# Six more places for the last weights, held in buffers of split values, and slot products in two passes

## The diff under test

- `prefetch` gets six more DMAs behind the w2 units: units 3, 5, 6, 8, 9 and 10 of w2 are copied from the input in DRAM to six tensors `spare` in DRAM, 1 MB each. SP waits for their end (`spare_in`) ahead of its fourth w1 piece.
- `x_hi` and `x_lo` of a parity now lie in one tile `x_split` of 8 KB a partition. `PLACES` gets six more entries of the kind "tiles": the two `x_split`, both `w1_hi` and both `w1_lo`. Each is used once, by the load of the unit that has a spare copy, and waits for `h_made`: 256 (last block begun) for one `x_split`, 286 for `w1_hi[0]` and `w1_lo[0]`, 288 for `w1_hi[1]`, `w1_lo[1]` and the other `x_split`. The 13 old places are used again in turn for loads 19 to 47. There are 19 places.
- Five of the loads (0 to 4: three in `xraw`, one in `x_split`, the early ring place) are issued between w1 pieces of the last block (behind pieces 262, 266, 270, 274, 282 of 0 to 287).
- All 16 loads of s_w1 come ahead of the 16 of s_w2. PE does the first product of all experts, each followed by the turn of the expert before, and then all second products; each second product counts its two halves separately in `so_made`, so that a half releases its place.

```diff
+SPARE_UNITS = [3, 5, 6, 8, 9, 10]
...
-        x_hi = [sb(f"x_hi{i}", [P, DK, BT], F32R) for i in range(2)]
-        x_lo = [sb(f"x_lo{i}", [P, DK, BT], F32R) for i in range(2)]
+        x_split = [sb(f"x_split{i}", [P, 2, DK, BT], F32R) for i in range(2)]
...
+        PLACES = [("x", rows_of_x(i), NB) for i in range(3)] \
+            + [("tiles", split_place(x_split[(NB - 2) % 2][:, :, :, :].rearrange("p a k n -> p (a k n)")).rearrange("p (k n) -> p k n", k=DK), LAST)] \
+            + [("slots", four(i), last_user(i)) for i in EARLY_RING] \
+            + [("tiles", split_place(w[0][:, :, :]), TILES - BLOCKS[NB - 1]) for w in (w1_hi, w1_lo)] \
+            + [("raw", w1_raw[:, 0:4, :], W1_PIECES - 1)] \
+            + [("tiles", split_place(w[1][:, :, :]), TILES) for w in (w1_hi, w1_lo)] \
+            + [("tiles", split_place(x_split[(NB - 1) % 2][:, :, :, :].rearrange("p a k n -> p (a k n)")).rearrange("p (k n) -> p k n", k=DK), TILES)] \
+            + [("slots", four(i), last_user(i)) for i in LATE_RING]
...
+                if k < N_PLACES:
+                    kind, _, count = PLACES[k]
+                    if kind == "x":
+                        sp.wait_ge(x_low, count)
+                    elif kind == "tiles":
+                        sp.wait_ge(h_made, count)
+                        rows = spare[k]
+                    elif kind == "slots":
+                        sp.wait_ge(g_made, count)
+                    else:
+                        sp.wait_ge(w_low, count)
...
+            sp.wait_ge(spare_in, 16 * len(spare))
+            EARLY_AT = [PIECES * UNITS * (NB - 1) + n for n in (6, 10, 14, 18, 26)]
+            for p in range(RAWS, W1_PIECES):
+                load_w1(p)
+                if p in EARLY_AT:
+                    load_tail(EARLY_AT.index(p))
+            for k in range(len(EARLY_AT), LOADS):
                 load_tail(k)
...
+            for e in range(E):
+                first_product(e)
+                if e >= 1:
+                    turn_parts(e - 1)
+            turn_parts(E - 1)
+            for e in range(E):
+                for n in range(2):
+                    second_product(e, n)
             pe.wait_ge(so_kept, 1)
...
-            act.wait_ge(so_made, E)
+            act.wait_ge(so_made, 2 * E)
...
+        spare = {u: nc.dram_tensor(f"spare{u}", (P, FB, DM), F32).ap() for u in SPARE_UNITS}
...
+            for u in SPARE_UNITS:
+                sp.dma_start(spare[u], w2_u[u // HALVES, u % HALVES, :, :, :]).then_inc(spare_in, 16)
```

More of the change, by code:

```diff
@@ L538, in tokens_of, with mixtures @@
     return out
-def mixtures(nc, w1, w2, s_w1, s_w2, out, ident, xraw, wring, gate, phi_sb, gate_made, phi_in, w2_in, ring, pv, shared):
+def mixtures(nc, w1, w2, s_w1, s_w2, out, ident, xraw, wring, gate, phi_sb, gate_made, phi_in, w2_in, ring, pv, shared, spare, spare_in):
     BLOCKS = [2] * (TT // 2)
@@ L628, in mixtures @@
         misc = shared
+        x_hi = [x[:, 0, :, :] for x in x_split]
+        x_lo = [x[:, 1, :, :] for x in x_split]
         x_flat = xraw[:, :, :].rearrange("p a s -> p (a s)")
@@ L728, in last_user @@
             return max(QUADS * place_of(n)[0] + place_of(n)[1] // COLS + 1 for n in tiles)
-        RING_PLACES = sorted([i for i in range(0, 36, 4)], key=last_user)
+        RING_PLACES = sorted([i for i in range(0, 4 * (SLOTS_H // 4), 4)], key=last_user)
         EARLY_RING = [i for i in RING_PLACES if last_user(i) <= G_ALL - QUADS]
         LATE_RING = [i for i in RING_PLACES if last_user(i) > G_ALL - QUADS]
-        PLACES = [rows_of_x(i) for i in range(3)] + [four(i) for i in EARLY_RING] + [w1_raw[:, 0:4, :]] + [four(i) for i in LATE_RING]
+        W1_PIECES = PIECES * UNITS * NB
@@ L734, in mixtures @@
         N_PLACES = len(PLACES)
-        N_EARLY = 3 + len(EARLY_RING)
+        N_EARLY = 4 + len(EARLY_RING)
         LOADS = UNITS + 4 * E
         tail_in = [sem(f"tail_in{i}") for i in range(N_PLACES)]
-        def tail(k):
-            return PLACES[k % N_PLACES], tail_in[k % N_PLACES], 16 * (k // N_PLACES + 1)
+        place_of_load, load_count, last_load = list(range(N_PLACES)), [1] * N_PLACES, [None] * N_PLACES
+        again = [i for i in range(N_PLACES) if PLACES[i][0] != "tiles"]
+        for k in range(N_PLACES, LOADS):
+            i = again[(k - N_PLACES) % len(again)]
+            last_load.append(max(m for m in range(k) if place_of_load[m] == i))
+            place_of_load.append(i)
+            load_count.append(load_count[last_load[k]] + 1)
@@ L771, in _ @@
                 load_w2(u)
-            for p in range(RAWS, PIECES * UNITS * NB):
-                load_w1(p)
             def load_tail(k):
@@ L778, in load_tail @@
                     rows = w2_u[k // HALVES, k % HALVES, :, :, :]
-                else:
[L780 to L794, removed]
+                elif k < UNITS + 2 * E:
+                    rows = s_w1_u[(k - UNITS) // 2, (k - UNITS) % 2, :, :, :]
+                else:
+                    rows = s_w2_u[(k - UNITS - 2 * E) // 2, (k - UNITS) % 2, :, :, :]
@@ new lines, in load_tail @@
+                if k < N_PLACES:
[9 more added lines that the diff above has]
+                        sp.wait_ge(w_low, count)
+                else:
+                    was = last_load[k]
@@ L801, in _ @@
+                sp.dma_start(place, rows).then_inc(arrived, 16)
+            sp.wait_ge(spare_in, 16 * len(spare))
[5 more added lines that the diff above has]
+            for k in range(len(EARLY_AT), LOADS):
                 load_tail(k)
@@ L1030, in first_product @@
                 for n in range(2):
-                    weights, arrived, count = tail(UNITS + 4 * e + n)
+                    weights, arrived, count = tail(first_load(e, n))
                     pe.wait_ge(arrived, count)
@@ L1037, in first_product, with turn_parts @@
                     last.then_inc(part_made, 1)
-            first_product(0)
-            for e in range(E):
+            def turn_parts(e):
                 for n in range(2):
@@ L1048, in _, with second_product @@
                 last.then_inc(h2_made, 1)
-                if e + 1 < E:
-                    first_product(e + 1)
+            def second_product(e, n):
+                weights, arrived, count = tail(second_load(e, n))
+                pe.wait_ge(arrived, count)
                 pe.wait_ge(h2_kept, e + 1)
[L1052 to L1058, removed]
-                last.then_inc(so_made, 1)
+                for j in range(FB):
+                    last = pe.matmul(g_ps[j * SLOTS:(j + 1) * SLOTS, :], h2[:, e * HB + n * FB + j, :], weights[:, j, :],
+                                     start=(e == 0 and n == 0), stop=(e == E - 1 and n == 1))
+                last.then_inc(so_made, 1)
+            for e in range(E):
[6 more added lines that the diff above has]
+                    second_product(e, n)
             pe.wait_ge(so_kept, 1)
```

17 lines of the change are left out of this document (13 added, 4 removed).

## The program it belongs to

```python
# 1. attention: q, k, v are (4, 8, 1152, 64); queries are pooled by two
q_pool = q.reshape(B, H, S // 2, 2, D).mean(axis=3)
attn = softmax(q_pool @ k.T / sqrt(D))
x = (attn @ v) as (2304, 512)
# 2. mixture of 8 experts over all 2304 tokens, F = 1024
P = exp(x @ w_gate - max)           # then 8 rounds of row and column scaling
x2 = sum over e of P[:, e] * (relu(x @ w1[e]) @ w2[e])
# 3. soft mixture: 8 experts x 4 slots = 32 slots, with weights of its own
logits = x2 @ phi                   # (2304, 32)
d, c = softmax over tokens, softmax over slots
slot_in = d.T @ x2                  # (32, 512)
slot_out[e] = relu(slot_in[e] @ s_w1[e]) @ s_w2[e]
out = c @ slot_out                  # (2304, 512)
```

## The kernel as it stood

| | us |
|---|---|
| time, median of 3 runs (1849.67 to 1853.55) | 1850.42 |
| time of the profiled execution | 1851.95 |
| its span | 1850.1 |
| PE busy / share of the span | 1792.9 / 97% |
| DVE busy | 1014.4 |
| ACT busy | 779.7 |
| POOL busy | 427.6 |

### Profiler output for the unedited kernel

How to read it: one execution, slowest core, us unless ns; L and a number is a source line. 1 busy time by engine, 2 the same in 40 slices (tenths; PEclk the granted TensorE clock), 3 DMA queues, 4 the chain that set the end, 5 groups by cost and what they waited for, 6 DMA issues and landing times.

```text
span 1850.1 us, 30964 instructions
## 1 busy us (share of the span) xinstructions
PE 1792.9 (97%) x12845; PEld 1288.5 (70%) x12845; DVE 1014.4 (55%) x1280; ACT 779.7 (42%) x1145; POOL 427.6 (23%) x319
## 2 busy tenths in 40 slices
PE   6999999999999999999999999999999999998778
PEld 5777777777766777777777777777777777776223
DVE  5677676766754455555555555555555555554001
ACT  2444444444446544444444444444444444443001
POOL 3778777787770000000000000000000000000000
PEclk8999999999999999999999999999999999999668
DMA  9122131231007444444444444444444444445997
GB/s 244 40 64 54 40 78 40 49 68 40 27 1 251 139 157 149 137 137 137 137 148 137 137 143 132 147 138 136 150 136 138 147 136 143 132 138 205 387 386 270
DMA packets 178427, 253.28 MB, mean 137 GB/s; under 512 B 46960, under 2 KB 65392, under 8 KB 178288
## 3 DMA queue, kind: packets, MB, share of 16 engines
q1 hardware_dynamic: 178288, 251.30, 42.7%
HBM read 246.55 MB, written 4.72 MB: 136 GB/s over the span
## 4 chain that ended last, share of the span: by engine, by line
PE 62%; DMA 5%; ACT 1%; DVE 1%; SPq 1%; issue 0%
PE ring L906 43%; PE ring L916 7%; PE ring L927 4%; PE pv L962 3%; DMA hring<-in_moe_w_dram 2%; DMA xraw<-in_moe_w_dram 2%; DMA wring<-in_moe_w_dram 1%; PE ring L818 1%; PE ring L1065 1%; PE ring L829 1%; SPq L782 1%; PE pv L1057 1%; DVE w_lo L1187 0%; ACT w_hi L1082 0%; PE ring L962 0%; ACT hring L1089 0%
## 5 line engine op out<-in xcount | busy, mean ns | idle before, releaser
L906 PE MATMUL ring<-w_hi,x_hi 128*128 128x512 f32 x1152 | 478.8, 416 | 2.1 <-DVE w_lo L1187 2.1
L906 PE MATMUL ring<-w_hi,x_lo 128*128 128x512 f32 x1152 | 453.1, 393 | 0.0
L906 PE MATMUL ring<-w_lo,x_hi 128*128 128x512 f32 x1152 | 449.8, 390 | 0.0
L1187 DVE TENSOR_TENSOR w_lo<-w_raw,w_hi 128x1024 fp32r<-128x1024 f32 x288 | 352.4, 1224 | 148.9 <-ACT w_hi L1082 148.9
L1229 DVE COPY h_t<-ring 128x512 f32<-128x512 f32 x288 | 199.0, 691 | 277.5 <-PE ring L916 277.5
L501 POOL TENSOR_TENSOR acc<-acc,pt 128x576 f32<-128x576 f32 x217 | 307.2, 1416 | 72.9 <-ACT pt L377 59.5
L1082 ACT ACTIVATE w_hi<-w_raw 128x1024 fp32r<-128x1024 f32 x288 | 301.9, 1048 | 0.0
L438 DVE TENSOR_REDUCE neg_part<-ring 116x2 f32<-116x768 f32 (+1 forms) x240 | 222.8, 947 | 103.5 <-PE ring L276 99.2
L377 ACT ACTIVATE pt<-ring 128x576 f32<-128x576 f32 x288 | 181.7, 650 | 225.8 <-PE ring L293 225.8
L906 PEld LDWEIGHTS ring<-w_hi,x_hi 128*128 128x128 f32 x1152 | 216.6, 188 | 75.4 <-issue 36.2
L906 PEld LDWEIGHTS ring<-w_hi,x_lo 128*128 128x128 f32 x1152 | 216.1, 188 | 50.2
(11 more groups left out here) (186 smaller groups left out, 1998.1 us busy)
## 6 DMA issues: line engine op xcount, KB each, us to landing
w_raw<-in_moe_w_dram SPq DMA_DIRECT2D x288, 512.0 KB, 3.3
wring<-in_moe_w_dram SPq DMA_DIRECT2D x33, 1024.0 KB, 11.7
hring<-in_moe_w_dram SPq DMA_DIRECT2D x15, 1024.0 KB, 14.3
xraw<-in_moe_w_dram SPq DMA_DIRECT2D x12, 1024.0 KB, 14.3
q_raw<-in_q_dram SPq DMA_DIRECT2D x32, 288.0 KB, 5.2
k_raw<-in_k_dram SPq DMA_DIRECT2D x32, 288.0 KB, 6.4
v_raw<-in_v_dram SPq DMA_DIRECT2D x32, 288.0 KB, 3.2
out_dram<-wring SPq DMA_DIRECT2D x18, 256.0 KB, 2.0
```

The costliest lines, as they stand in the source:

```text
L906: last = pe.matmul(h_ps[n % 3][:, :], a[b % 2][:, k, toks], w[:, k, :], start=(k == 0 and m == 0), stop=(k == DK - 1 and m == 2))
L1187: dve.tensor_tensor(w1_lo[v % 2][:, 2 * c:2 * c + 2, :], w1_raw[:, 2 * (p % RAWS):2 * (p % RAWS) + 2, :], w1_hi[v % 2][:, 2 * c:2 * c + 2, ...
```

## Timing with the edit

The kernel now needs 0.94% less time.

The changed kernel takes 1835.42 us (median of 4 runs, 1833.73 to 1837.53), the kernel before beside it 1851.99 (4 runs, 1849.67 to 1855.07). The ratio is 0.9906, 95% interval 0.9891 to 0.9922: 14 to 20 us faster, 16.6 by the medians, where 18.6 was forecast. A later set of runs of the same kernel gave 0.9903 (0.9886 to 0.9919), which agrees.

The account below looks back on a forecast made before the run. The prediction took the kernel's end to be bound by the DMA stream of loads. PE finishing 20.5 us earlier, less 1.9 for a lower output clock, gave -18.6: 1850.42 to 1831.8 us, range 1829 to 1835, to 1838.5 with rivals.

Parts of the forecast that it names:

- the forecast's own range without the rivals: Whole kernel's time if the main forecast (chance 0.76) holds: 1829 to 1835 us.
- The stream starts earlier: Tail: the 43 loads left at the ring places start 16.6 us earlier, as loads 5 to 10 go out sooner.
- The hole before the ring places: Load queue just before the ring places come free at 1705.11: some 0.3 us left of the dry stretch.
- the microsecond of first holes: Start of the ring stream: 1 us of holes taken as gone, since places are there before the queue asks.
- its own forecast: Profiled execution of the whole kernel: 1851.95 - 18.6 = 1833.4 us.
- The order: Kernel's end: 5.1 us behind the last arrival become 1.9; output starting at the lower clock costs +1.9 us.
- Does PE keep up?: Tail's expert products: PE, working without a pause, gets its higher clock and catches up with the loads; no cost.
- Rival 1: Slot products: PE stays at 1.2 GHz and becomes the bound, 5 us later, 1837; chance 0.10.
- Early loads beside w1: Last block: a load delays a w1 piece by up to 2.7 us, covered by 5.2 us of slack; cost 0.
- The copies: Attention: six DRAM to DRAM copies fit in 37.4 us of slack, free above 168 GB/s; cost 0.
- rival 2: Attention: copies at 130 to 168 GB/s make PE and POOL wait up to 11 us, 1832 to 1843; chance 0.06.
- Rival 4: Tail: the dry stretch isn't filled and only the new order is won, 1849, within 0.2%; chance 0.03.

Follow-up runs that it names:

- One place: Changed kernel keeping only one of its six new places (load 3's, an x_split), early loads kept, against the kernel before: ratio 0.9976.
- late issues: Changed kernel with all 19 places and the copies, but loads 0 to 4 issued behind the last w1 piece, against the kernel before: ratio 0.9915.
- places alone: Everything of the change but the product order (19 places, copies, five early loads; experts staggered as before), against the kernel before: ratio 0.9914.
- six copies: Kernel before plus six 1 MB DRAM to DRAM copies and the wait for their end, nothing else, against the kernel before: ratio 1.0001.
- twelve copies: Kernel before plus twelve 1 MB DRAM to DRAM copies and the wait for their end, against the kernel before: ratio 1.0007.
- eighteen copies: Kernel before plus eighteen 1 MB DRAM to DRAM copies and the wait for their end, against the kernel before: ratio 1.0114.
- order alone: New order of products and loads with 13 places, no copies, no early loads, against the kernel before: ratio 0.9990.
- 14 matmuls: Changed kernel plus 14 added matmuls, results unread, between the last second products, against the kernel before: ratio 0.9898.
- 16 matmuls: Changed kernel plus 14 added matmuls between the last second products and two at the last block's hand-over, against the kernel before: ratio 0.9894.
- large rows: Changed kernel with 32 of the 48 last loads in rows of 8 KB instead of 2 KB, turns strided by four, against the kernel before: ratio 0.9878.
- large rows, 16 matmuls: Changed kernel with both the 8 KB rows (strided turns) and the 16 added matmuls, against the kernel before: ratio 0.9937.

## Review

### Why the prediction was right

The forecast was 1831.8 us in 1829.0 to 1838.5; 1835.42 lies in it, and the gain, 16.6 us, is nine tenths of the forecast. It lies a little beyond 1835, the end of the forecast's own range without the rivals. Of the 3.6 us between, 1.6 are the kernel before, which had 1851.99 in these runs and 1850.42 in the runs that the forecast started from. By its steps:

- *The stream starts earlier*, -16.6 less small things. Right in kind: loads 5 to 7 and 8 to 10 go out when tiles 285 and 287 are made. The places without the order gave 15.9 us. One place gave 4.4 us with the order's 1.9 in it by the ratios, so about 2.5 us for one load, or 3.8 by the medians (5.5 less 1.7); 2.71 lies between, and the runs fix it no better. Two terms were too kind. The hole before the ring places was put at 0.3 us; it lacks 1.8 us of stream. And the microsecond of first holes that I took as gone is still there: 351 and 342 GB/s over 1710 to 1718 lack 0.8 us. From load 5's issue to the last landing the trace has 1812.63 - 1690.31 = 122.3 us, the prediction 1808.1 - 1688.5 = 119.6: 2.7 us more.
- The profiled execution is 4.1 us over its own forecast (1837.53 against 1833.4). 2.7 of these are the stream, 1.8 are the start of the tail (load 5 at 1690.31 for 1688.5), which lies 5.1 us apart in the two profiles of this kernel, and 0.4 went the other way in the output.
- Why the hole is larger: the first of the d products run at half clock (0.50 over 1706 to 1710), and SP waits for them. Between the first issue into the ring and the next group lie 1712.40 - 1707.89 = 4.5 us, against 2.8 before (from 1705.11 to 1707.91). This clock was full in the profile before and I carried its times over without asking what held it up.
- *The order*, -3.2 + 1.9: measured 1.7 alone by the medians, with an interval from 0.2 to 3.5. Last product 1.93 us (1.94 expected), output 17.19 (17.6). That the output came out near is in part luck. The reason given for it, that waits before the output cost it the clock and a PE with hardly a hole keeps it, does not decide by itself: the run with late issues has the waits and an output of 15.72 us, and the places alone, with the old order, have 18.06.
- *Does PE keep up?* Here the step failed that said a PE without pauses would get its clock back. In the windows 1762 to 1774 PE is busy 4.00 of 4.00 and the clock stays at 0.50; it rises at about 1784, with one pause of 0.93 us at 1776 between. In the first pass an expert then costs 7.1 us against the 5.42 of its loads. The end didn't suffer, for the reason given beside it: the second pass has 1 us to spare a load even at 1.2 GHz, and PE waits for data again from 1788.48 on. Rival 1 was thus half true; with the strided turns it shows how near it lay.
- *Early loads beside w1* at 0: no wait of PE or ACT for `w_raw` appears (DVE's releases cost PE 2.2 us in all for 2.1 before), and with late issues the time can't be told from this one.
- *The copies* at 0: 1.0001, with the turning point found at twelve. These copies write 342 GB/s and read as much. So the figure that I weighed (Trainium skill, HBM Reference, section Specifications (TRN2): about 358 GB/s effective for a core, half of its domain's bandwidth) is not a limit on both sides together here. Beside rival 2 I wrote that 168 GB/s is under half of any rate seen; it is not under half of the 315 GB/s of the stores.
- *Rival 4*, no gain from the places, is ruled out by the run with the places alone.

What stays open is what sets the clock at two places. The table has every profile. *Tail* runs from the end of tile 285's products (which load 5's issue follows within 0.1 us where it waits for them) to the end of the span. *Gap* is the time between SP's first issue into the ring and the next group, 4.5 us where the d products begin at half clock.

| kernel | tail | gap | output |
|---|---|---|---|
| before | 161.6 | 2.8 | 15.72 |
| six copies / twelve copies | 161.7 / 163.6 | 2.8 / 2.8 | 15.72 / 17.45 |
| eighteen copies | 162.1 | 4.5 | 15.72 |
| order alone | 163.3 | 4.5 | 18.26 |
| one place | 158.6 | 2.8 | 18.36 |
| places alone | 149.9 | 4.5 | 18.06 |
| changed, two profiles | 145.4 / 145.4 | 4.5 / 4.5 | 17.19 / 17.75 |
| late issues | 144.9 | 4.5 | 15.72 |
| 14 matmuls | 145.1 | 4.5 | 15.72 |
| 16 matmuls | 143.7 | 2.9 | 15.72 |
| large rows | 142.5 | 4.5 | 17.34 |
| large rows, 16 matmuls | 150.9 | 2.9 | 15.72 |

The half clock in the d products is there in all six profiles of kernels with 19 places that add no matmuls there, and in two of six with 13 or 14 places. The two kernels with added matmuls there had 2.9 us in place of 4.5. That is suggestive of PE's waits and no proof of what the places have to do with it. The output is at full clock in all three profiles with added matmuls, in one of six with the new order and without them, and in three of five with the old order. The table also shows how small the order's part is: in its one profile the tail is longer than before, with the d products at half clock in it, so its 1.7 us stand on the times alone.

### What to carry to other kernels

Where the end of a kernel streams weights, the gain is the number of loads that stand behind the last gate, times the time of one; buffers whose last reader is done before the gate are worth one load each, and issuing earlier is worth little once the queue no longer runs dry. A background copy is free up to the slack of the next load on its queue, which one window and two rows of the trace give, and then costs its full length. Ask about row length too: larger rows took 2.9 us from the tail in a few lines, about as much as one more place. And before adding work that fills waits, check that the other changes have left those waits there.

### What the runs showed of the hardware

- DRAM to DRAM copies of 1 MB, read in rows of 2 KB, took 3.06 us each in a row of 18, 342 GB/s written beside as much read.
- Loads in rows of 8 KB ran at 420 GB/s over 20 us (2.50 us a load, large rows, 1778 to 1798), those in rows of 2 KB at 387 (2.71).
- PE busy without a pause did not bring the clock back in the first pass. In the changed kernel it ran at 0.50 from 1762 to 1776 without a hole, and, but for one pause of 0.93 us, on to about 1784; in its second profile, with PE busy 4.00 of 4.00 in each window, from 1742 to 1770. Both times a wait for a load of 1.2 to 1.5 us had come just before. In the second pass (window 1782 to 1786: 0.73) and in the output (1818 to 1822: 0.96) it did rise.
- Turns that read their columns with a stride of four elements took 2.01 us for 4 matmuls at a granted clock of 1.00 and 2.01 us at 0.50, as the large rows with added matmuls show. Without the stride such rows took 1.03 and 1.85 us. The strided ones don't follow the clock.

```profile
1737.00:1741.00 4.00, 4.00 (x23) 3.52 (x16) 0.00 (x0) 0.32 (x1) 0.00 (x0) 1.00 1.06 389
1751.00:1755.00 4.00, 4.00 (x19) 3.51 (x16) 0.00 (x0) 0.00 (x0) 0.00 (x0) 0.50 1.05 387
...
1739.37 2.01 PE L1091 MATMUL ring<-stacked,h_t 128*128 128x4 f32 x8
...
1753.38 2.01 PE L1091 MATMUL ring<-stacked,h_t 128*128 128x4 f32 x8
```

The first window holds all but the last 0.4 us of the row at 1739.37 (a window over 1739.4 to 1741.3 has 1.00 too), the second the row at 1753.38 but for as little.
